# Attention and two MLP stages on one core: the loads, scores and turns of the prelude in another order

### Which function is being tuned?

```python
def _attn_ref(q, k, v):
    q_d = q.reshape(B, H, Sd, 4, D).mean(axis=3)      # k_d and v_d likewise, Sd = 144
    out_up = np.repeat(sm_attn(q_d, k_d, v_d), 4, axis=2)
    mask = np.abs(pos[:, None] - pos[None, :]) < 4
    scores = np.where(mask, scale * q @ k.T, -1e9)
    return out_up + softmax(scores) @ v
def _moe_ref(x, w_in, w_out, s, b):                   # 1152 tokens, 512 -> 2048 -> 512
    r = np.maximum(x @ w_in, 0.0)
    return (s * (r * r) + b) @ w_out
def _moe2_ref(x, domain_probs, w1, w2):               # 4 experts, 512 -> 1024 -> 512
    for e in range(E):
        out += p[:, e:e + 1] * (np.maximum(x @ w1[e], 0.0) @ w2[e])
```

### What does the change do?

Loads: the queries of unit 0 go out ahead of the first third of the keys, those of unit 1 ahead of the second third; the first half chunk of weights goes ahead of the queries of unit 2. The second 64 rows of unit 1's queries are spread by VectorE, as unit 0's were, and no longer by ScalarE. TensorE forms the scores of both units, then the pooled scores of both, then turns, and the first pooled turn follows the second turn. The orders on ScalarE, VectorE and GpSimd are changed with it, and the products into an unused bank that end the prelude are two and not three.

```diff
--- before.py
+++ after.py
@@ -470,7 +470,7 @@
                     e.wait_ge(q_spread0, 1)
                     e.wait_ge(pooled_q, 2)
                 else:
-                    e.wait_ge(q_spread, 2 * unit - 1)
+                    e.wait_ge(q_spread, 2 * unit - 2)
                     e.wait_ge(pooled_q, 2 * unit)
                 load_q(unit).then_inc(ld_q, 16)
 
@@ -488,18 +488,18 @@
             def load_third(third):
                 e.dma_start(k_all[0][:, third, :, :], k_d[0, third]).then_inc(ld_k0[third], 16)
 
+            load_q(0).then_inc(ld_q, 16)
             load_third(0)
-            load_q(0).then_inc(ld_q, 16)
+            load_q(1).then_inc(ld_q1, 16)
             load_third(1)
-            load_q(1).then_inc(ld_q1, 16)
             load_third(2)
             e.dma_start(v_tok[:, :, :], vtok_d).then_inc(ld_vtok, 16)
             for par in range(2):
                 load_v(0, par).then_inc(ld_v, 16)
             for par in range(2):
                 load_v(1, par).then_inc(ld_v1, 16)
+            load_half(0, 0)
             load_q(2).then_inc(ld_q2, 16)
-            load_half(0, 0)
             load_half(1, 0)
             load_half(0, 1)
             load_half(1, 1)
@@ -793,18 +793,19 @@
             e.wait_ge(ld_k0[0], 16)
             e.wait_ge(bf16_done, 2)
             scores(0)
-            pooled_scores(0)
-            e.wait_ge(q_spread, 3)
+            e.wait_ge(q_spread, 2)
+            e.wait_ge(q_spread0, 2)
             e.wait_ge(zero_q1, 2)
             e.wait_ge(ld_k0[1], 16)
             scores(1)
+            pooled_scores(0)
+            pooled_scores(1)
             turn(0)
-            pooled_scores(1)
-            pooled_turn(0)
             sum_values()
 
             e.wait_ge(at_copied, 1)
             turn(1)
+            pooled_turn(0)
             pooled_turn(1)
             e.wait_ge(ld_v, 32)
             e.wait_ge(atp_copied, 1)
@@ -814,7 +815,7 @@
             values(1)
             pooled_values(1)
 
-            for i in range(3):
+            for i in range(2):
                 e.matmul(banks[:, 5, :], ident, work0["a_loc"][:, 0:512], start=True, stop=True)
 
 
@@ -835,7 +836,7 @@
                     mlp_down(n - 2)
                 for unit, stage in later_units(n):
                     if stage == 1:
-                        e.wait_ge(q_spread, 2 * unit + 1)
+                        e.wait_ge(q_spread, 2 * unit)
                         if unit >= UNITS_PER_BATCH:
                             e.wait_ge(ld_kbuf, kbuf_loaded(unit))
                         else:
@@ -890,7 +891,8 @@
                     e.wait_ge(zero_q1, 1)
                 elif unit >= 2:
                     e.wait_ge(scored, 1 if unit == 2 else unit)
-                for par in range(2 if unit else 1):
+
+                for par in range(2 if unit >= 2 else 1):
                     rows = slice(64 * par, 64 * par + 64)
                     src = loaded_q(unit)[rows].rearrange("p h (g s) -> p (h g) s", s=QS)
                     e.activation(q_of(unit)[rows, :, par, :], src, ACT.Copy).then_inc(q_spread, 1)
@@ -1017,13 +1019,13 @@
             spread_queries(0)
             spread_queries(1)
             exps(0)
+            exps(1)
             pooled_exps(0)
-            exps(1)
             copy_turned(0)
             pooled_exps(1)
-            copy_pooled_turned(0)
             copy_pooled_v()
             copy_turned(1)
+            copy_pooled_turned(0)
             copy_pooled_turned(1)
             split_high((0, 0))
             copy_up(0)
@@ -1292,6 +1294,11 @@
                     e.wait_ge(acc_done, ROWS * (expert - 1) + q + 1)
                     e.scalar_tensor_tensor(dst, src, p_col, dst, ALU.mult, ALU.add).then_inc(acc_done, 1)
 
+            def spread_second(unit):
+
+                src = loaded_q(unit)[64:128].rearrange("p h (g s) -> p (h g) s", s=QS)
+                e.tensor_copy(q_of(unit)[64:128, :, 1, :], src).then_inc(q_spread0, 1)
+
             def pool_third(third):
 
                 e.wait_ge(ld_k0[third], 16)
@@ -1309,17 +1316,20 @@
             e.tensor_copy(mask16[:, :, :], mask).then_inc(bf16_done, 1)
             e.tensor_copy(ident16[:, :], ident).then_inc(bf16_done, 1)
             e.wait_ge(ld_q, q_loaded(0))
-            e.tensor_copy(q_buf[64:128, :, 1, :], q_in[64:128].rearrange("p h (g s) -> p (h g) s", s=QS)).then_inc(q_spread0, 1)
+            spread_second(0)
             pool_third(0)
+            e.wait_ge(ld_q1, 16)
+            e.wait_ge(zero_q1, 1)
+            spread_second(1)
+            maxima(0)
             pool_third(1)
-            maxima(0)
             pool_third(2)
+            maxima(1)
             normalise(0)
             pooled_maxima(0)
-            maxima(1)
+            normalise(1)
+            pooled_maxima(1)
             pooled_normalise(0)
-            pooled_maxima(1)
-            normalise(1)
             pooled_normalise(1)
             sum_up(0)
             x_low(0)
@@ -1481,8 +1491,9 @@
             pool_queries(0)
             e.wait_ge(zero_q1, 2)
             pool_queries(1)
+            split_low(PRELUDE_SPLITS[0])
             pool_queries(2)
-            for block in PRELUDE_SPLITS:
+            for block in PRELUDE_SPLITS[1:]:
                 split_low(block)
             for n in range(MLP_STEPS):
                 for block in SPLITS[n]:
```

### What does the profiler show before the change?

One profiled execution on the slowest core, in us unless ns is written; L12 is line 12 of the kernel. 1 busy time (PEld: TensorE's weight loads), 2 busy tenths in 40 slices (PEclk: granted clock), 3 DMA queues, 4 the chain that ended last, 5 costly groups with the idle time before them and its releaser, 6 DMA issues.

```text
span 633.4 us, 11293 instructions
## 1 busy us (share of the span) xinstructions
PE 618.8 (98%) x4754; PEld 574.0 (91%) x4754; DVE 284.1 (45%) x477; ACT 236.1 (37%) x443; POOL 243.7 (38%) x210
## 2 busy tenths in 40 slices
PE   4999999999999999999999999999999999999997
PEld 3699999999999999999888999888999888999886
DVE  7555663534336333656332356332356332455332
ACT  4765563334323524455221244320344420343220
POOL 5575461010002624775720185620286620384000
PEclk9999999999999999999999999999999999999999
DMA  9794320100000004011100410100420100310111
GB/s 295 272 322 153 71 63 1 51 31 2 1 1 1 1 33 167 34 35 34 33 1 0 167 40 28 35 0 1 167 67 1 34 1 17 150 34 2 51 50 50
DMA packets 9206, 39.53 MB, mean 62 GB/s; under 512 B 1196, under 2 KB 1324, under 8 KB 7604
## 3 DMA queue, kind: packets, MB, share of 16 engines
q1 hardware_dynamic: 9012, 38.70, 18.4%
q10 hardware_dynamic: 144, 0.12, 0.1%
HBM read 36.45 MB, written 2.36 MB: 61 GB/s over the span
## 4 chain that ended last, share of the span: by engine, by line
PE 94%; DVE 3%; ACT 1%; issue 1%; DMA 1%; SPq 0%; ACTq 0%; DVEq 0%
PE banks L785 31%; PE banks L708 28%; PE banks L675 15%; PE banks L695 14%; PE banks L635 1%; PE banks L584 1%; PE banks L647 1%; PE banks L597 1%; DMA q_in<-q_dram 1%; PE banks L613 1%; PE banks L606 1%; DVE banks L1279 0%; ACT g_hi L1058 0%; PE banks L818 0%; DVE g_lo L1281 0%
## 5 line engine op out<-in xcount | busy, mean ns | idle before, releaser
L708 PE MATMUL banks<-t_form,a_form 128*128 128x288 f32 x768 | 117.5, 295 | 0.0
L785 PE MATMUL banks<-w_hi,eg_hi 128*128 128x512 f32 x288 | 112.1, 389 | 0.0
L785 PE MATMUL banks<-w_hi,eg_lo 128*128 128x512 f32 x288 | 112.1, 389 | 0.0
L785 PE MATMUL banks<-w_lo,eg_hi 128*128 128x512 f32 x288 | 112.0, 389 | 0.0
L708 PEld LDWEIGHTS banks<-t_form,a_form 128*128 128x128 f32 x768 | 107.2, 188 | 0.0
L675 PE MATMUL banks<-x,w_hi 128*128 128x384 f32 x376 | 98.2, 342 | 0.5 <-DVE g_lo L1281 0.5
L708 PE MATMUL banks<-b_form,a_form 128*128 128x288 f32 x576 | 92.1, 295 | 0.1
L708 PEld LDWEIGHTS banks<-b_form,a_form 128*128 128x128 f32 x576 | 81.8, 188 | 0.6 <-ACT m_sum L995 0.4
L1014 ACT ACTIVATE eg_hi<-h 128x1024 fp32r<-128x1024 f32 x36 | 38.2, 1060 | 118.5 <-PE banks L785 118.5
L675 PEld LDWEIGHTS banks<-x,w_hi 128*128 128x128 f32 x376 | 67.2, 188 | 2.2 <-issue 0.7
L1279 DVE SCALAR_TENSOR_TENSOR banks<-g_full,consts,banks 128x384 f32<-128x384 f32 x48 | 29.9, 622 | 78.5 <-ACT g_full L1054 78.4
(11 more groups left out here) (115 smaller groups left out, 844.7 us busy)
## 6 DMA issues: line engine op xcount, KB each, us to landing
a_raw<-w_dram SPq DMA_DIRECT2D x16, 512.0 KB, 3.4
w_lo_full<-w_dram SPq DMA_DIRECT2D x4, 2048.0 KB, 8.2
w_raw<-w_in_dram SPq DMA_DIRECT2D x3, 1024.0 KB
w_raw<-w_out_dram SPq DMA_DIRECT2D x3, 1024.0 KB
v_buf<-vwin_dram SPq DMA_DIRECT2D x12, 216.0 KB
q_in<-q_dram SPq DMA_DIRECT2D x6, 384.0 KB, 5.9
out_dram<-acc SPq DMA_DIRECT2D x6, 256.0 KB, 2.0
v_tok<-vtok_dram SPq DMA_DIRECT2D x1, 1280.0 KB, 9.0
```

The source lines that it names most:

```text
L708: mm = e.matmul(bank_of(u, which), w, m, start=start and k == 0 and j == 0, stop=k == KB // 2 - 1 and j == 2, skip_group_check=True)
L785: mm = e.matmul(bank, a[:, f, :], w[:, f, :], start=(f == 0 and j == 0), stop=(f == E_BLOCKS - 1 and j == 2))
```

### How fast was the old version?

| | before |
|---|---|
| median of three runs | 634.83 us (634.71 to 635.17) |
| the profiled execution's own time | 635.16 us |
| its span | 633.4 us |
| TensorE matmul busy | 618.8 us (98%) |
| VectorE busy | 284.1 us (45%) |
| ScalarE busy | 236.1 us (37%) |
| GpSimd busy | 243.7 us (38%) |
| mean DMA rate | 62 GB/s |

### What was predicted before the run?

The prelude was taken to bound the first MLP product's start at 28.14 us, with any earlier start kept whole to the end. Softmax 1.2 us plus unused product 0.6 us gave 1.8 us saved, so 633.0 us, range 631.8 to 634.3 us.

### Did it help?

About level: a run takes 0.28% more time than it did.

The changed kernel takes 636.50 us (median of 17 executions, 635.50 to 638.93), the kernel before 634.88 us (17 executions, 634.42 to 635.86): a ratio of 1.0028, with a 95% interval of 1.0019 to 1.0037. It is slower by 1.62 us.

The account below looks back on a forecast made before the run.

Parts of the forecast that it names:

- 1.2 us saved in the softmax chain: Softmax chain of both units in the prelude: filling most of VectorE's 1.67 us idle from 10 to 15 us saves about 1.2 us.
- 0.6 us by leaving out one unused product: End of the prelude: the third unused product costs some 0.6 us past x's last high part, ready at 27.38 us.
- What is saved passes through the turns and values: Behind the softmax: the saving of about 1.2 us reaches the end of the pooled values, at 25.20 us.
- The stall of 0.83 us ahead of the pooled values: TensorE's wait of 0.83 us ahead of the pooled values may go or stay; it was counted as staying.
- The loads of weights and values land in time: Loads in the prelude: those of weights and values should still land in time; no time was put on this.
- The strongest way to slower: TensorE, idle between shorter filler and MLP, then runs slowly: first 4 us of MLP take some 3.5 us more, giving 636.5 us.
- The chance given to a slower kernel: Whole kernel: slower by over 0.2% was given a chance of 0.07.

### Why was the prediction wrong?

The forecast was 633.0 us: 1.2 us saved in the softmax chain, and 0.6 us by leaving out one unused product. The step that failed first is the 1.2 us. The waits of VectorE that it was taken from were filled, and the softmax still ended 0.15 us later.

**The main cause.** Two meetings behind the softmax chain set when the first MLP product can start, and the change made both worse. In the profiled execution the last high part of x, the input of that product, was ready at 28.73 us and not at 27.38 us, 1.35 us later. Of these, 0.76 us was there when TensorE went on with the pooled values of unit 0 (22.85 against 22.09 us), where it waits for instructions. The other 0.59 us came at the first low part of x, which VectorE made in 1.56 us and not in 0.97 us beside a weight split on GpSimd. Before, the unused products ran on after x was ready, and the MLP product started 0.76 us behind x; now it starts 0.40 us behind it. So it starts 0.99 us later, and the second up product 1.10 us later, of the 1.62 us that the medians differ by.

1. GpSimd's weight splits (the low parts of the weights) run beside VectorE's low parts of x. In the whole change GpSimd pools the queries of unit 2 between its first and second split, and the second starts at 25.43 us, just ahead of VectorE's low part at 25.55 us; before, it started 0.72 us ahead. VectorE's second sum stands behind the low part and waits for 0.59 us, and the rest of x with it. In all eleven traces a low part that starts while a split runs ends 0.41 or 0.42 us behind the split (before: 25.70 behind 25.28 us, in the whole change 27.11 behind 26.70 us), and one with no split beside it takes 0.55 us; so the cost is what is left of the split. The page "SBUF — State Buffer" of the Trainium skill, section "Who interferes with whom", says that a VectorE instruction with two inputs in SBUF waits for a GpSimd instruction that reads SBUF, and the other way round; the low parts and the splits are such, and these rows agree. With the GpSimd order and its two loads alone changed, the kernel took 636.22 us against 634.95 us, 1.27 us more by the medians (0.8 us by the ratio of 1.0013, whose 95% go from 1.0000 to 1.0027), with three low parts at 3.98 us instead of 2.05 us. The GpSimd order isn't the only thing that brings them together: with the loads of queries and keys alone changed the first low part took 1.60 us too.
2. TensorE's instructions for the rest of unit 0's pooled values come by a DMA packet that starts at 19.15 to 20.50 us in the eight traces that idle there, and TensorE goes on 2.4 to 2.6 us behind it, whether it has come there at 20.78 or at 22.17 us. In the whole change the packet started at 20.46 us and not at 19.49 us; with the loads of queries and keys alone changed, at 20.01 us. With the loads of unit 1's values, and all behind them, held back until those of unit 0 had landed, it came at 16.2 us and the idle time was gone, so it waits for the transfers ahead of it. The page "Runtime: NRT & Kernel Launch", section "Instruction fetch mechanics", of the Trainium skill says that blocks of 16 KiB are fetched through a queue of the sequencer's own while the block before runs, at a cost that is mostly hidden. The size agrees with the packets here; the cost doesn't, as idle times of 0.34 to 1.67 us at this one place show, and here the measurement decides.
3. In about half of the executions of the changed kernel (8 of 17, against 9 of 82 of the kernel before) the mean clock is under 0.9985; those have a median of 637.57 us, the others 636.13 us. With the third unused product put back the granted clock was 0.50 from about 22 to 32 us in the trace, after an idle time of 1.67 us in the pooled values. That such an idle time is what lowers the clock in the changed kernel itself is not shown, as its own trace is at full clock.

So of the 1.62 us, about 1.25 us is there at full clock (636.13 less 634.88), and 1.10 us is seen in the trace; the rest of the median goes with the clock.

Which part of the change brings this about is shown from one side. Put on the kernel before, the orders of the loads and of GpSimd and the two unused products cost 1.47 us by themselves (636.39 against 634.92 us), with the old order of scores and turns and the old spread of the queries; so that much comes without the new order. In four variants with the GpSimd order changed the first MLP product started at 27.24 to 28.12 us, no later than the 28.14 us of before, and the second up product still started 0.96 to 2.58 us later than before: the low parts of x and the next block of instructions took the lead away. From the other side it is open: with the GpSimd order put back in the changed kernel it took 636.70 us, with the mean clock under 0.9985 in 4 of 6 executions, and with the packet's idle time taken away 636.80 us. Each of the two stands behind the other, and their shares in the whole change are seen in one trace only.

**Step by step.**

- *The waits of VectorE from 10 to 15 us can be filled, saving 1.2 us by the end of the softmax.* They were filled (VectorE is busy for 4.72 of these 5 us), but the last product ended at 19.03 us, 0.15 us later: in place of 1.2 us saved, nothing was. The pooled scores start 1.00 us later, at 11.14 us. Of that, 0.86 us is the second third of the keys, which VectorE pools behind unit 0's maxima now, and 0.15 us is there when the maxima start: the first copy of query rows takes 0.96 us instead of 0.56 us, as GpSimd's add starts 0.04 us ahead of it and not 0.05 us behind. The copy that VectorE took over lasts 0.93 us but ends at 8.34 us, with unit 0's scores, which the maxima need anyway. Then all 48 matmuls of the pooled scores run at the slow early pace, 2.10 and 1.58 us with 0.41 us of idle time between, where the second 24 took 0.87 us before. Whether the new order of scores and turns won anything by itself isn't settled: with the old order and the rest changed, executions above the clock mark had a median of 636.84 us, 0.7 us more than those of the whole change, but their trace loses the time at the low parts of x, and its first MLP product started 1.08 us earlier.
- *What is saved passes through the turns and values.* This would have failed too. When TensorE came to the values 0.77 us earlier than in the changed kernel, with one pooled turn put back, it went on in the pooled values only 0.35 us earlier, and the kernel took 637.45 us.
- *The stall of 0.83 us ahead of the pooled values is a duration that goes or stays.* It is no duration: its end goes with a packet, and its start with the work before. It was 0.88 us in the changed kernel, and both ends had moved by 0.7 to 0.8 us.
- *The third unused product costs 0.6 us; then the MLP waits for x.* It does wait for x, but x's last high part came at 28.73 us and not at 27.38 us, so nothing was won. With the third product put back the kernel was no faster: 638.10 us, with the mean clock under 0.9985 in 5 of 6 executions.
- *The loads of weights and values land in time.* The chain of the changed kernel shows no wait for them.
- *The strongest way to slower is a lower clock behind shorter filler.* It was put at 636.5 us, and that the median is just that is luck. In the trace the eight matmuls behind the idle time of 1.21 us ahead of the MLP took 1.57 us, no longer than the 1.65 us of before, and the execution took 636.25 us at full clock. Where a trace of a variant shows a lower clock, of 0.50, it follows idle times ahead of the filler, and more filler at the end didn't prevent it. The chance given to a slower kernel was too small. What would have pointed there was in the trace of before: 0.83 us of idle time with no releaser, just where the saving had to pass.

### What carries over to other kernels?

An idle time with no releaser in the middle of one engine's stream is a place to look into the DMA queues for an instruction packet: work moved ahead of it won little here until the packet itself came sooner. Before an order is changed on GpSimd, list the VectorE instructions with two SBUF inputs that will run beside it then, for a split that starts just ahead of such an instruction holds it up almost to the split's whole length: 1.56 us here against 0.55 us with no split beside it. Follow that up to the product that reads the result, as an earlier first product was lost again at the low parts in four variants. And take a start that every variant shares (here the second up product, after which 600.3 to 600.4 us remain) as a measure beside the medians, since it separates a real gain from a clock that differs between executions.

### What did the hardware show that was not expected?

- A 16 KB packet of the instruction queue stands behind bulk loads: with the loads of unit 1's values, and those behind them, held back, it started at 16.2 us instead of 20.46 us. From its start to TensorE's next matmul it is 2.39 to 2.60 us in eight traces.
- The same matmuls run at two paces while the granted clock in the table reads 1.00: 26 pooled-score matmuls took 2.10 us in the changed kernel and 1.14 us in the one with the pooled turn put back, both from 11 us on. So the clock column doesn't tell the two paces apart there, and what sets them isn't shown.
- TensorE's granted clock fell to 0.50 at about the end of an idle time: of 1.67 us with the third product put back, of 1.37 us with the pooled turn put back. The page "TensorE: Matmul & The Clock Gate" of the Trainium skill, Part 1, "What's actually happening", names two levels, 1.2 and 2.4 GHz; the 0.50 and 1.00 of the stretches agree.
- A wait of TensorE delays what comes next twice: where it waited for the low parts of x in the GpSimd order alone, the idle time at the following block of instructions grew as well, from 0.49 to 0.90 us. The packet of that block started at 31.50 us and not at 29.97 us, so this one came later with TensorE's own progress.
- GpSimd waits for VectorE as VectorE does for GpSimd, by who starts first: with the GpSimd order alone changed, splits that started while a low part ran took 1.46 to 1.60 us instead of 1.27 us.
